# Router logits of one batch in token blocks of 384 with the router weights stationary, and one loop for the late slots

## The diff under test

In the first batch's routing the six transposes are copied to one buffer of 768 tokens. After the seventh step's first half, the four 128-row parts of the router weights, padded with zeros from 16 to 32 columns, are the stationary operand, each in its own 32 columns of TensorE, and 384 tokens move past each: eight products instead of 24. ScalarE copies the four stacked partial sums of each block from PSUM, and six products with a matrix of ones and zeros (`fold`) add the four parts and bring the tokens back to the partitions. The routing steps that follow come one step later. GpSimd clears `wr` and builds `fold` at the start. At the end, TensorE's late slots are all in one loop with conditions, GpSimd's final conditions run from the highest count down, and before its last scatter GpSimd waits for the last product and clears one small tile.

```diff
-        wr = own("wr", [P, KT, 2 * E])
+        wr = own("wr", [P, KT, QUAD])            # QUAD = P // KT = 32
+        fold = own("fold", [P, 2 * E])
...
+            sp.wait_ge(wr_cleared, 1)
             for r, ap in enumerate((r_gate, r_scale)):
...
+            pool.memset(wr[:, :, :], 0.0).then_inc(wr_cleared, 1)
+            pool.memset(fold[:, :], 0.0).then_inc(fold_built, 1)
+            for m in range(KT):
+                pool.wait_ge(fold_built, m + 1)
+                pool.affine_select(out=fold[:, :], in_=fold[:, :], compare_op=ALU.not_equal, fill=1.0,
+                                   base=-m * QUAD, pattern=[[-1, 2 * E]], channel_multiplier=1).then_inc(fold_built, 1)
...
-            for t in range(NT - 1, SLOTS):
+            for t in reversed(range(NT - 1, SLOTS)):
                 with pool.If(slots == t + 1):
+
+                    pool.wait_ge(y_done, t + 1)
+                    pool.memset(awake[:, :], 0.0)
                     scatter(t)
...
+            def route_parts():
+                pe.wait_ge(wr_in, 32)
+                pe.wait_ge(rt_emptied, TPB)
+                for i in range(CPB):
+                    for c in range(KT):
+                        mm = pe.matmul(ps[c * QUAD:(c + 1) * QUAD, X2_B[i], 0:CH], wr[:, c, :],
+                                       x2T_all[:, c, i * CH:(i + 1) * CH], start=True, stop=True)
+                    mm.then_inc(parts_done, 1)
+
+            def add_parts():
+                pe.wait_ge(fold_built, 1 + KT)
+                pe.wait_ge(parts_out, CPB)
+                for t in range(TPB):
+                    pe.matmul(ps[:, LG_B, t * 2 * E:(t + 1) * 2 * E], parts[:, t // TPC, t % TPC * P:(t % TPC + 1) * P],
+                              fold[:, :], start=True, stop=True).then_inc(lg_done, 1)
...
                 half_step(2 * s)
                 if i < TPB:
                     turn_x2(i)
+                if i == TPB:
+                    route_parts()
                 half_step(2 * s + 1)
-                if i < TPB:
-                    logits(i)
+                if i == TPB:
+                    add_parts()
...
-            with pe.Fori(NT // 2, SLOTS // 2 - 1) as j:
+            with pe.Fori(NT // 2, SLOTS // 2) as j:
                 with pe.If(slots > 2 * j):
                     slot_step(2 * j, 1)
                     with pe.If(slots > 2 * j + 1):
                         slot_step(2 * j + 1, 0)
-            with pe.If(slots > SLOTS - 2):
-                slot_step(SLOTS - 2, 1)
-                with pe.If(slots > SLOTS - 1):
-                    slot_step(SLOTS - 1, 0)
             results(last, bank=LAST_Y_B)
...
+            def copy_parts():
+                for i in range(CPB):
+                    act.wait_ge(parts_done, i + 1)
+                    act.activation(parts[:, i, :], ps[:, X2_B[i], 0:CH], ACT.Copy).then_inc(parts_out, 1)
```

More of the change, by code:

```diff
@@ L92, in sparse_attention_moe @@
     UNIT_STEP = 5
+    QUAD = P // KT
     FK = FE // P
@@ L191, in sparse_attention_moe @@
         woraw = at("woraw", R + 60 * KB, [P, WO_RING, DM])
+        x2T_all = at("x2T_all", R + 48 * KB, [P, KT, S])
+        parts = at("parts", R + 60 * KB, [P, CPB, CH])
         th = at("th", T, [P, 2, CH])
@@ L295, in sparse_attention_moe @@
         counts = own("counts", [P, 3], I32)
+        awake = own("awake", [P, 1])
         assert BASE + kept[0] <= 229368, kept[0]
@@ L344, in sparse_attention_moe @@
         wr_in = sem("wr_in")
+        wr_cleared = sem("wr_cleared")
+        fold_built = sem("fold_built")
+        parts_done = sem("parts_done")
+        parts_out = sem("parts_out")
         rt_filled = sem("rt_filled")
@@ L731, in gather @@
                     pool.wait_ge(xs_turned, t - 1)
+                col = min(t, SLOTS - 1)
                 pool.indirect_dma_start(xs[:, t % 2, :], None, x2_rows,
-                                        bass.IndirectOffsetOnAxis(ap=gidx[:, t:t + 1], axis=0))\
+                                        bass.IndirectOffsetOnAxis(ap=gidx[:, col:col + 1], axis=0))\
                     .then_inc(xs_in[t % 2], 16)
@@ L764, in slot_step @@
                     low_rows(t + 1)
-                if t < SLOTS - 3:
+                if t < SLOTS - 2:
                     gather(t + 3)
@@ L782, in _ @@
                         pool.wait_ge(y_stored[r], 16 * ((t + 2 - r) // 2))
-                        pool.wait_ge(xs_in[r], 16 * ((min(t + 4, SLOTS) - 1 + r) // 2))
+                        pool.wait_ge(xs_in[r], 16 * ((min(t + 4, SLOTS + 1) - 1 + r) // 2))
         @block.tensor
@@ L935, in turn_x2 @@
                 mm.then_inc(rt_filled, 1)
+            def route_parts():
[12 more added lines that the diff above has]
+                              fold[:, :], start=True, stop=True).then_inc(lg_done, 1)
             def logits(t):
-                if t == 0:
-                    pe.wait_ge(wr_in, 32)
                 for i, (lo, _) in enumerate(ROUTES):
@@ L946, in logits @@
                 for c in range(KT):
-                    mm = pe.matmul(ps[:, LG_B, t * 2 * E:(t + 1) * 2 * E], x2T[:, t % 2, c, :], wr[:, c, :],
+                    mm = pe.matmul(ps[:, LG_B, t * 2 * E:(t + 1) * 2 * E], x2T[:, t % 2, c, :], wr[:, c, 0:2 * E],
                                    start=(c == 0), stop=(c == KT - 1))
@@ L1087, in _ @@
                     turn_x2(i)
+                if i == TPB:
+                    route_parts()
                 half_step(2 * s + 1)
-                if i < TPB:
-                    logits(i)
-                if i == TPB + 1:
+                if i == TPB:
+                    add_parts()
+                if i == TPB + 2:
                     pe.wait_ge(r_built, R_CONSTS)
@@ L1095, in _ @@
                     count_first().then_inc(rank_done, 1)
-                if i == TPB + 4:
+                if i == TPB + 5:
                     slot_first()
@@ L1217, in slot_step @@
                 hidden(t)
-                if not (isinstance(t, int) and t == SLOTS - 1):
-                    turn_rows(t + 1, r_next)
+                turn_rows(t + 1, r_next)
                 results(t - 1, between=lambda: turn_hidden(t))
@@ L1354, in high_a @@
                         act.wait_ge(wo_split[r], FT // 2)
+                if t >= TPB:
+                    act.wait_ge(lg_done, TPB)
                 act.activation(ah[t % 2][:, lo:hi, :], acts[:, lo:hi, tokens(t)], ACT.Copy).then_inc(a_high, 1)
@@ L1358, in copy_x2 @@
                 act.wait_ge(rt_filled, t + 1)
-                need(act, lg_done, t - 1)
-                act.activation(x2T[:, t % 2, :, :], ps[:, TURN_B, :].rearrange("p (t n) -> p t n", n=P), ACT.Copy)\
-                   .then_inc(rt_emptied, 1)
+                turned = ps[:, TURN_B, :].rearrange("p (t n) -> p t n", n=P)
+                if t < TPB:
+                    act.activation(x2T_all[:, :, tokens(t)], turned, ACT.Copy).then_inc(rt_emptied, 1)
+                else:
+                    need(act, lg_done, t - 1)
+                    act.activation(x2T[:, t % 2, :, :], turned, ACT.Copy).then_inc(rt_emptied, 1)
+            def copy_parts():
+                for i in range(CPB):
+                    act.wait_ge(parts_done, i + 1)
+                    act.activation(parts[:, i, :], ps[:, X2_B[i], 0:CH], ACT.Copy).then_inc(parts_out, 1)
             def exponents(i, lo, hi):
@@ L1464, in _ @@
                 if i == TPB:
+                    copy_parts()
+                if i == TPB + 1:
                     exponents(0, *ROUTES[0])
@@ L1839, in _ @@
                     low_a(TPB, 1)
-                if i == TPB - 1:
+                if i == TPB:
                     dve.wait_ge(r_built, R_CONSTS)
                     choose(0)
-                if i == TPB:
+                if i == TPB + 1:
                     exponents(0, 1, *ROUTES[0])
-                if i == TPB + 1:
+                if i == TPB + 2:
                     dve.tensor_copy(vals[:, :, 0], iota_tok[:, :])
                     scales(0, *ROUTES[0])
-                if i == TPB + 2:
+                if i == TPB + 3:
                     choose_first(places(0))
-                if i == TPB + 4:
+                if i == TPB + 5:
                     dve.wait_ge(slot_first_done, 1)
```

## What the kernel has to compute

```python
# attention: 2 batches x 8 heads x 768 tokens x 64; x below is its output, 1536 x 512
g = x @ w_gate                                   # 512 x 1536
x = (g * sigmoid(g) * (x @ w_val)) @ w_out       # dense layer, 1536 x 512 out
logits = x @ r_gate                              # 512 x 8
e_idx = argmax(logits, axis=1)
gate_w = softmax(logits)[arange(N), e_idx]
eom = sigmoid(x @ r_scale)                       # 512 x 8
for e in range(8):                               # w1: 512 x 1024, w2: 1024 x 512
    mask = e_idx == e
    out[mask] = gate_w[mask, None] * eom[mask, e, None] * (relu(x[mask] @ w1[e]) @ w2[e])
```

## Baseline

| what | before |
|---|---|
| median of 3 runs | 579.83 us |
| profiled execution: its time / its span | 580.75 us / 579.0 us |
| TensorE busy | 562.1 us, 97% of the span |
| TensorE's share of the chain that ended last | 92% |
| VectorE / ScalarE / GpSimd busy | 226.8 / 214.1 / 201.8 us |
| TensorE busy from 233 us to 280 us | 47.00 of 47.00 us |
| TensorE busy from 560 us to 579 us | 9.09 of 19.00 us, granted clock 0.81 |

### Profiler output for the unedited kernel

One profiled execution on the slowest core, in us unless ns is written; L12 is line 12 of the kernel. 1 busy time (PEld: TensorE's weight loads), 2 busy tenths in 40 slices (PEclk: granted clock), 3 DMA queues, 4 the chain that ended last, 5 costly groups with the idle time before them and its releaser, 6 DMA issues.

```text
span 579.0 us, 10000 instructions
## 1 busy us (share of the span) xinstructions
PE 562.1 (97%) x3654; PEld 493.1 (85%) x3655; DVE 226.8 (39%) x444; ACT 214.1 (37%) x398; POOL 201.8 (35%) x171
## 2 busy tenths in 40 slices
PE   8999999999999999999999999999999999999984
PEld 7578989899999888999999988887788888888863
DVE  3695465554447222214623242316758052400000
ACT  5586543554445111222222234240243443344330
POOL 4436342233565200031322307000147545545441
PEclk9999999999999999999999999999999999999997
DMA  9999932211542301012132014301247332211110
GB/s 212 209 224 229 205 82 57 57 38 37 182 121 62 92 36 37 19 38 73 38 91 72 2 58 179 110 18 37 70 166 277 106 109 87 77 36 38 53 40 19
DMA packets 86714, 53.44 MB, mean 92 GB/s; under 512 B 46479, under 2 KB 77199, under 8 KB 86672
## 3 DMA queue, kind: packets, MB, share of 16 engines
q1 hardware_dynamic: 84352, 45.52, 30.1%
q0 software_dynamic: 2320, 7.34, 3.7%
HBM read 46.56 MB, written 6.55 MB: 92 GB/s over the span
## 4 chain that ended last, share of the span: by engine, by line
PE 92%; DVE 3%; issue 1%; DMA 1%; ACT 1%; POOL 0%; SPq 0%; POOLq 0%; DVEq 0%
PE ps L901 12%; PE ps L903 12%; PE ps L902 12%; PE ps L1170 8%; PE ps L1172 8%; PE ps L1171 8%; PE ps L919 6%; PE ps L921 6%; PE ps L920 6%; PE ps L792 2%; PE ps L839 2%; PE ps L1196 2%; PE ps L947 2%; PE ps L815 2%; DVE sc L1602 1%
## 5 line engine op out<-in xcount | busy, mean ns | idle before, releaser
L901 PE MATMUL ps<-xTh,wh 128*128 128x384 f32 x384 | 133.1, 347 | 0.0
L903 PE MATMUL ps<-xTh,wl 128*128 128x384 f32 x384 | 128.9, 336 | 0.0
L902 PE MATMUL ps<-xTl,wh 128*128 128x384 f32 x384 | 128.6, 335 | 0.0
L673 POOL TENSOR_TENSOR wl<-wraw,wh 128x1024 fp32r<-128x1024 f32 x24 | 58.9, 2455 | 176.1 <-ACT wh L1330 176.1
L901 PEld LDWEIGHTS ps<-xTh,wh 128*128 128x128 f32 x384 | 72.2, 188 | 2.1 <-issue 1.1
L902 PEld LDWEIGHTS ps<-xTl,wh 128*128 128x128 f32 x384 | 72.3, 188 | 0.1
L903 PEld LDWEIGHTS ps<-xTh,wl 128*128 128x128 f32 x384 | 72.1, 188 | 0.0
L1343 ACT ACTIVATE th<-ps 128x384 f32<-128x384 f32 x48 | 23.6, 491 | 114.3 <-PE ps L903 114.3
L919 PE MATMUL ps<-woh,ah 128*128 128x512 f32 x144 | 57.4, 398 | 0.6 <-DVE acts L1644 0.6
L1635 DVE SCALAR_TENSOR_TENSOR u<-th,ps 128x384 f32<-128x384 f32 x48 | 26.6, 554 | 76.5 <-ACT th L1343 76.5
L921 PE MATMUL ps<-woh,al 128*128 128x512 f32 x144 | 56.3, 391 | 0.0
(11 more groups left out here) (224 smaller groups left out, 908.7 us busy)
## 6 DMA issues: line engine op xcount, KB each, us to landing
staged<-in_moe_w SPq DMA_DIRECT2D x24, 512.0 KB, 4.2
wraw<-in_moe_w_gate SPq DMA_DIRECT2D x24, 256.0 KB, 3.1
wraw<-in_moe_w_val SPq DMA_DIRECT2D x24, 256.0 KB, 3.5
vw<-in_v SPq DMA_DIRECT2D x20, 192.0 KB, 5.1
kraw<-in_k SPq DMA_DIRECT2D x12, 256.0 KB, 4.9
qraw<-in_q SPq DMA_DIRECT2D x12, 256.0 KB, 5.3
vraw<-in_v SPq DMA_DIRECT2D x6, 512.0 KB, 7.0
woraw<-in_moe_w_out SPq DMA_DIRECT2D x12, 256.0 KB, 5.2
```

The costliest lines, as they stand in the source:

```text
L673: pool.tensor_tensor(wl[:, r, :, :], wraw[:, r, :, :], wh[:, r, :, :].bitcast(F32), ALU.subtract)\
L901: pe.matmul(o, wh[:, n % 2, part, col], xTh[b][:, t, tok], start=(t == 0), stop=False)
L902: pe.matmul(o, wh[:, n % 2, part, col], xTl[b][:, t, tok], start=False, stop=False)
L903: mm = pe.matmul(o, wl[:, n % 2, part, col], xTh[b][:, t, tok], start=False, stop=(t == KT - 1))
```

## Measured

Run time went down by 0.76%.

The kernel after takes 575.91 us (median of 6 runs, 575.43 to 576.45), against 580.27 us for the kernel before in the same measurement (579.46 to 581.57): ratio 0.9924, 95% interval 0.9912 to 0.9936, so 4.4 us faster. In two later measurements the kernel before took 579.70 and 579.61 us; against these it is 3.7 to 3.8 us.

What follows compares the result with a forecast made beforehand. TensorE was taken to bound the routing, and a chain through TensorE's last product, ScalarE and GpSimd's scatter the end. Gains of 1.5 + 0.4 + 1.1 = 3.0 us gave 576.8 us, range 574.6 to 578.9 us.

Steps and rivals of the forecast that it cites:

- The routing, forecast as 1.5 us: First batch's routing on TensorE: new products, adding and changes of form take 3.4 us against 4.9 us, a gain of 1.5 us.
- the copies of ScalarE and the later routing steps: First batch's routing: ScalarE's two copies fit behind the half step between them, routing work moves by a step; no new wait.
- The overlap of the four column groups: Routing's 16 new records on TensorE: 5.7 us in series, 2.0 us if they overlap 2.8 times.
- two changes of form: Routing on TensorE, new kernel: two changes of form were counted at 0.2 us together.
- The adding of the parts: Routing on TensorE: 12 records at 0.10 us each add the parts, 1.2 us.
- TensorE's late loop, forecast as even: End of the kernel: one more loop pass skipped, one large block less jumped over, about even.
- The forecast's way to a slower kernel: Column groups not overlapping lose 2.2 us, longer loop 0.8 us, GpSimd gains 1.5 us: about 581.3 us; slower by over 0.2%: 0.06.
- The low clock in the profiled execution of before: End of the kernel: after 2.19 us of standing still, TensorE runs some matmuls at 0.43 us, at a lower clock.
- GpSimd, forecast as 1.5 us: GpSimd's end: 0.4 us from waking it before the scatter and 1.1 us behind the scatter.
- Six conditions fewer behind the scatter: From the scatter's end to the span's end: 1.1 us of 5.2 us comes back.
- Clearing a small tile ahead of the scatter: Ahead of GpSimd's last scatter, which starts 0.8 us after ScalarE's result: waking GpSimd earlier may give 0.4 us.

## Review

### Why the forecast of a gain was right, and what it had wrong

**What made the kernel faster.** Mainly the routing: its stretch of TensorE's work is 2.4 us shorter. To this come 1.0 us of idle time ahead of TensorE's last product (2.19 us to 1.15 us) and 0.5 us behind GpSimd's last scatter (5.16 us to 4.64 us). These make 3.9 us; without a fall of the clock the kernels differ by 3.6 us (579.5 us, from two later measurements, against 575.9). The clock adds to this: in 11 of 52 runs of the kernel before it fell for the last product, which makes a run about 1.5 us longer, and in none of the 6 runs after. The routing's gain reached the end because TensorE's late loop, the one with conditions over slots 12 and up, was changed with it. The new routing with the old late code took 581.6 us and was slower than before (ratio 1.0027, 1.0016 to 1.0038), though its own stretch was 2.4 us shorter. The late loop changed alone gained 0.8 us.

**The routing, forecast as 1.5 us, is 2.4 us.** The reasoning held: TensorE had no idle time there, so what its products take less reached the end of that stretch; the copies of ScalarE and the later routing steps made no new wait. The size was off in two terms. The overlap of the four column groups was read off products in four corners of the array (2.8 times), which gave 2.0 us; it is 1.43 us. With all parts in one column group the same 16 records took 5.35 us instead of 1.50 and the kernel 4.3 us more, so this overlap is what the routing's gain rests on. The Trainium skill (TensorE: Matmul & The Clock Gate, Why this matters for your kernels) gives 2.38 times for three column tiles of 32 columns with 512 moving ones; with four and 384 moving columns, this case has 3.6 times. The second term is what is lost around each place where the routing's plain fp32 products break the series of dense ones: two changes of form were counted for the new kernel (0.2 us; they are 0.3), none for the six of the old one, which cost 0.5 us. Whether the other number format or the break as such costs this was not tested. The adding of the parts was right, 1.26 us against 1.2.

**TensorE's late loop, forecast as even, gains 1.0 us.** The step that failed set one more skipped pass against one block less to jump over, without a price for either. The traces have both: a pass whose two slots are not used takes TensorE's instruction stream 0.76 us, the branch over the block of the two last slots took 1.62 us. With only the late loop changed, the idle time fell from 2.19 to 1.27 us and the kernel took 578.9 us against 579.7. Not all of a skipped pass becomes idle time, since the stream runs ahead of the matmuls: three skipped passes take 2.3 us, and without them 1.27 us of idle time went and the kernel gained 1.2 us. The Trainium skill (Runtime: NRT & Kernel Launch, Instruction fetch mechanics) says that a branch taken to a block that is not held must wait for its fetch. The traces agree as far as they go: this branch took 1.5 to 3.8 us where those at the end of a pass took 0.1 to 0.2 us, and it ended 1.4 us after a packet of 16 KB of instructions had landed, in all five kernels that have it. What fills these 1.4 us they do not show.

**What the forecast did not see at all: where the code lies counts.** The new routing takes 39 instructions fewer on TensorE, which moves all late code forward. With the old late code this raised the idle time ahead of the last product from 2.19 to 4.18 us; in the profiled execution half of that product then ran at 1.2 GHz, and the clock was low in all 12 runs. With 39 instructions of waits already met put in at the start, the idle time was 2.15 us again and, without a fall of the clock, the kernel took 576.9 us. The change escapes this because its loop ends right before the last product, without such a branch. The forecast's way to a slower kernel (column groups that do not overlap, and a longer loop) named the right engine and the right place, but not this cause. The extra 2 us are in one branch, 3.77 us instead of 1.62, and the traces show a fetch that came late. An earlier branch jumps over slot 13, which is not used, in the pass of slot 12. In the four kernels in which the branch over the block is short (1.45 to 1.63 us), this earlier one takes 0.34 to 0.46 us, and a packet of instructions starts 1.1 to 1.2 us behind its start, ahead of the branch over the block. In the slow kernel the earlier branch takes 0.23 us, no packet follows it, and the packet comes 1.0 us into the branch over the block. That the 39 instructions decide in which 16 KB the earlier branch lands fits this, but it is an inference; the borders of the code were not looked at.

**The clock.** The low clock in the profiled execution of before was read as part of the kernel; it is a matter of some runs. Set against the idle time ahead of the last product, which is known from one execution of each kernel: at 4.2 us the clock fell in 12 of 12 runs, at 2.14 to 2.19 us in 20 of 74 (11 of 52 before, 7 of 12 and 2 of 10 in the two kernels with the waits put in), at 1.41 us and less in none of 36. Of these, 12 are runs of the kernel before with small products of no use behind its late loop, which shortened the gap from 2.19 to 1.41 us without an earlier start of the last product. Why the clock falls in one execution of a kernel and not in the next is open.

**GpSimd, forecast as 1.5 us, gives 0.5.** Six conditions fewer behind the scatter bring 0.52 us, 0.09 us each, not 1.1; in all kernels here with the old order the stretch is 5.1 to 5.2 us. Clearing a small tile ahead of the scatter, forecast as 0.4 us, gives nothing, as the timeline of GpSimd in the kernel after shows:

```profile
566.78 0.10 POOL L802 MEMSET awake<- 128x1 f32 x1 [3.00 <-PE ps L1213]
568.26 1.00 POOL L771 DMA_INDIRECT out<-ys,sidx  x1 [1.39 <-ACT ys L1572]
```

The clearing runs, but the scatter still starts 0.82 us after ScalarE's result (567.44 us), as before (0.83 us): that time is spent after the wait, not on waking. This part was read from the traces only; it was not run by itself.

### What to carry to other kernels

Where TensorE is never idle, a product with few moving columns and large stationary tiles can be turned round: make the small matrix stationary in separate column groups, move the long side, and add the parts with one more small product; it pays only as far as the groups overlap. An engine's time for skipped passes and jumps becomes idle time of its own as soon as it exceeds the work still in its queue: put the code that follows a data-dependent loop right behind it, and skip no more passes than needed. Look at the durations of the branches, which a view of the engine's busy time leaves out. When a part of a change is judged by itself, look at stretches of the trace that it did not touch, since fewer instructions ahead of a jump alone moved one kernel here by more than the part gained.

### What was not expected of the hardware

- The same late code, moved by 39 instructions of TensorE, had 4.18 us of idle time instead of 2.19; moved back, 2.15. One branch in it took 3.77, 1.62 and 1.63 us.
- The branch over the block of the two last slots ended 1.4 us after a 16 KB packet of instructions had landed, in five kernels of five.
- A skipped pass of the late loop took TensorE's instruction stream 0.76 us, of which nothing shows as long as matmuls are still in work.
- With the same program and an idle time of about 2.2 us, the clock fell in some runs and not in others (20 of 74). Where it fell most, after 4.18 us, it stayed at 1.2 GHz for 5.3 us of work.
- Four column groups of 32 ran plain fp32 products 3.6 times as fast as one.
